# Re-timing the weight splits of a fused attention and MoE kernel, and giving up a spare PSUM bank for a transpose

**Profile.** How to read it: one execution, slowest core, us unless ns; L and a number is a source line. 1 busy time by engine, 2 the same in 40 slices (tenths; PEclk the granted TensorE clock), 3 DMA queues, 4 the chain that set the end, 5 groups by cost and what they waited for, 6 DMA issues and landing times.

```text
span 720.8 us, 15010 instructions
## 1 busy us (share of the span) xinstructions
PE 703.4 (98%) x5139; PEld 645.7 (90%) x5140; DVE 322.9 (45%) x595; ACT 295.2 (41%) x697; POOL 128.1 (18%) x191
## 2 busy tenths in 40 slices
PE   5979999999999999999999999999999999999997
PEld 5979999999999999999999999878888888888885
DVE  3467654312235425441221558845456554562211
ACT  4567554422145435542211253434446544552121
POOL 6134120110020112110000001222222222222211
PEclk9999999999999999999999999999999999999999
DMA  9858221320012141113301023846265753511110
GB/s 299 258 176 271 74 68 37 104 88 1 1 66 60 32 153 56 56 45 134 145 1 44 2 85 126 274 165 224 78 224 182 234 186 124 191 34 44 32 44 30
DMA packets 48062, 80.13 MB, mean 111 GB/s; under 512 B 5325, under 2 KB 29901, under 8 KB 48016
## 3 DMA queue, kind: packets, MB, share of 16 engines
q1 hardware_dynamic: 42976, 64.01, 27.7%
q0 software_dynamic: 5040, 15.47, 6.1%
HBM read 70.03 MB, written 10.49 MB: 112 GB/s over the span
## 4 chain that ended last, share of the span: by engine, by line
PE 96%; ACT 1%; DVE 1%; DMA 0%; issue 0%; POOLq 0%; ACTq 0%; DVEq 0%
PE bank L471 28%; PE bank L473 27%; PE bank L472 27%; PE bank L557 3%; PE bank L708 3%; PE bank L528 2%; PE bank L544 2%; PE bank L686 1%; ACT prob L769 1%; PE bank L483 1%; PE bank L668 1%; DMA w3r<-in_w3T 0%; PE bank L511 0%; PE bank L507 0%; DVE w3l L993 0%; PE bank L505 0%
## 5 line engine op out<-in xcount | busy, mean ns | idle before, releaser
L471 PE MATMUL bank<-Wh,abh 128*128 128x272 f32 (+1 forms) x288 | 83.4, 290 | 0.0
L473 PE MATMUL bank<-Wh,abl 128*128 128x272 f32 (+1 forms) x288 | 82.0, 285 | 0.0
L472 PE MATMUL bank<-Wl,abh 128*128 128x272 f32 (+1 forms) x288 | 81.8, 284 | 0.0
L1059 DVE TENSOR_TENSOR wbuf<-raw,wbuf 128x1024 f32 (+1 forms) x64 | 75.3, 1221 | 12.8 <-ACT wbuf L841 12.6
L1376 POOL TENSOR_TENSOR prob<-prob,rec 128x384 f32<-128x384 f32 x48 | 47.2, 1003 | 181.0 <-DVE rec L983 181.0
L1257 DVE TENSOR_TENSOR hTl<-bank,hTh 128x512 fp32r<-128x512 f32 x44 | 28.4, 686 | 96.4 <-ACT hTh L899 92.7
L471 PE MATMUL bank<-wbuf,hTh 128*128 (+1 forms) x176 | 70.7, 402 | 0.6 <-issue 0.6
L471 PE MATMUL bank<-wbuf,xsTh 128*128 (+1 forms) x176 | 70.4, 400 | 0.0
L769 ACT ACTIVATE prob<-prob,nmx 128x128 f32<-128x128 f32 x144 | 55.9, 390 | 32.6 <-DVE nmx L975 32.6
L473 PE MATMUL bank<-wbuf,hTl 128*128 (+1 forms) x176 | 68.8, 391 | 0.0
L473 PE MATMUL bank<-wbuf,xsTl 128*128 (+1 forms) x176 | 68.6, 390 | 0.0
(11 more groups left out here) (199 smaller groups left out, 1452.0 us busy)
## 6 DMA issues: line engine op xcount, KB each, us to landing
raw<-in_expert_w SPq DMA_DIRECT2D x64, 512.0 KB, 4.5
qT<-in_qT SPq DMA_DIRECT2D x24, 192.0 KB, 3.1
kT<-in_kT SPq DMA_DIRECT2D x24, 192.0 KB, 3.6
x_rows<-x_sb POOLq DMA_DIRECT2D x18, 256.0 KB, 2.3
w3r<-in_w3T SPq DMA_DIRECT2D x8, 512.0 KB, 5.0
wo<-in_w_out SPq DMA_DIRECT2D x8, 256.0 KB, 6.9
woT<-in_w_outT SPq DMA_DIRECT2D x4, 512.0 KB, 7.1
vA<-in_v SPq DMA_DIRECT2D x16, 128.0 KB, 2.1
```

The lines of the kernel that those rows point to most:

```text
L471: pe.matmul(dst, lh, rh, start=first, stop=False)
L472: pe.matmul(dst, lh, rl, start=False, stop=False)
L473: return pe.matmul(dst, ll, rh, start=False, stop=last)
L1059: dve.tensor_tensor(wbuf[:, bass.ds(wcol(e, part, 1, c * PC), PC)], raw[part * NP1 + c][:, :], f32(wbuf[:, bass.ds(wcol(e, part, 0, c * PC ...
```

**Old kernel.**

| what | before |
|---|---|
| median of 3 runs | 722.35 us (721.11 to 722.52) |
| profiled execution's own time | 722.52 us |
| its span | 720.8 us |
| TensorE busy | 703.4 us, 98% |
| VectorE busy | 322.9 us, 45% |
| ScalarE busy | 295.2 us, 41% |
| GpSimd busy | 128.1 us, 18% |

**Reference program.**

```python
# q, k, v: (4, 8, 576, 64); x: (2304, 512)
rel = pos[:, None] - pos[None, :]
scores = where((rel >= 0) & (rel < 64), q @ k.T / 8, -1e9)   # band of 64 keys
attn = softmax(scores) @ v
x = attn.transpose(0, 2, 1, 3).reshape(2304, 512)
h = ((x @ w1) * (x @ w2)) @ w3            # w1, w2: (512, 1024), w3: (1024, 1024)
x = h @ w_out                             # (1024, 512)
# then top-1 routing over 8 experts, relu MLP (512 -> 1024 -> 512), two gates
```

**Patch.** It moves the high and low splits of the w3 slices one step earlier, and on VectorE puts them before the softmax sums. It moves most w1 and w2 splits one step later and reorders the loads, so that the loads of w3 come before others. Transposes always use banks 5 and 4, and therefore the third score of each batch waits for the copy of the first transpose out of bank 5; one wait on `o_lo` goes.

```diff
--- before.py
+++ after.py
@@ -253,7 +253,7 @@
                     for j in range(NGRP)] for odd in range(2)]
         unit_of = lambda p: divmod(p, NGRP)
         score_bank = lambda h: bank[5 + 2 * h]
-        turn_bank = lambda p, h: bank[4] if h else bank[5] if p else bank[6]
+        turn_bank = lambda h: bank[5 - h]
         buf_of = lambda p, h: p % 2 * 2 + h
         stat = lambda p, h: slice(buf_of(p, h) * 3, buf_of(p, h) * 3 + 3)
         stats = lambda p: slice(p % 2 * 6, p % 2 * 6 + 6)
@@ -318,12 +318,7 @@
             return i - 3 if i in (3, 4) else weighed(i - 2) if i > 4 else None
 
 
-        def w3_step(i):
-            it, n = w_order[i - 1]
-            return it + 3 if i >= 1 and n == 1 and it + 3 < KF else None
-
-
-        w12_steps = [3, 5, 7, 9] + list(range(10, len(w_order) - 2))
+        w12_steps = [4, 6, 8] + list(range(10, len(w_order) - 1))
         assert len(w12_steps) == 2 * KD
 
 
@@ -413,30 +408,31 @@
                 sp.wait_ge(o_done, u * NGRP - NGRP + j + 1)
                 load_v(u, j)
 
-            for j in range(NGRP):
-                load_qk(0, j)
+            load_qk(0, 0)
+            load_qk(0, 1)
+            load_qk(0, 2)
+            load_w3(3)
             load_v(0, 0)
             load_w12(0)
+            load_w3(4)
+            next_qk(1, 0)
             load_v(0, 1)
             load_w12(1)
-            load_v(0, 2)
-            load_w3(3)
-            next_qk(1, 0)
-            load_w3(4)
+            load_w3(5)
             next_qk(1, 1)
             next_qk(1, 2)
-            load_w3(5)
             load_w12(2)
+            load_v(0, 2)
             load_w12(3)
             next_v(1, 0)
             load_w3(6)
             load_w12(4)
+            next_v(1, 1)
             load_w12(5)
-            next_v(1, 1)
+            load_w3(7)
+            next_v(1, 2)
             load_w12(6)
-            load_w3(7)
             load_w12(7)
-            next_v(1, 2)
             with sp.Fori(2, UNITS // 2) as u:
                 for j in range(NGRP):
                     next_qk(u, j)
@@ -515,7 +511,7 @@
             def score(b, p):
                 G = b * NP + p
                 u, j = unit_of(p)
-                copied = b * NP if p <= 2 else G - 1
+                copied = G if p == 0 else G - 1
                 pe.wait_ge(qk_in[j], (b * (PAIRS // 2) + u + 1) * (16 * 2))
                 if copied > 0:
                     pe.wait_ge(pt_ok, 2 * copied - 1)
@@ -536,12 +532,10 @@
                 pe.wait_ge(masked, 2 * min(G + 2, (b + 1) * NP))
                 if G > 0:
                     pe.wait_ge(pt_ok, 2 * G)
-                if G > 0 and p == 0:
-                    pe.wait_ge(o_lo, G)
                 for h in range(2):
                     pe.wait_ge(p_ok, 2 * G + h + 1)
                     for i in range(3):
-                        mm = pe.transpose(turn_bank(p, h)[:, i * P:(i + 1) * P], prob[buf_of(p, h)][:, i * P:(i + 1) * P], ident[:, :])
+                        mm = pe.transpose(turn_bank(h)[:, i * P:(i + 1) * P], prob[buf_of(p, h)][:, i * P:(i + 1) * P], ident[:, :])
                     mm.then_inc(pt_done, 1)
 
             def value(b, p):
@@ -771,7 +765,7 @@
 
             def turn_out(b, p, h):
                 act.wait_ge(pt_done, 2 * (b * NP + p) + h + 1)
-                act.activation(pT[buf_of(p, h)][:, :], turn_bank(p, h)[:, 0:3 * P], ACT.Copy).then_inc(pt_ok, 1)
+                act.activation(pT[buf_of(p, h)][:, :], turn_bank(h)[:, 0:3 * P], ACT.Copy).then_inc(pt_ok, 1)
 
             def value_hi(b, p, parity):
                 act.wait_ge(o_done, b * NP + p + 1)
@@ -828,8 +822,8 @@
                     hi_w3(2)
                 if i == 1:
                     hi_wo(1)
-                if w3_step(i) is not None:
-                    hi_w3(w3_step(i))
+                if n == 1 and it + 3 < KF:
+                    hi_w3(it + 3)
                 if fold_scored(i) is not None:
                     exps(0, fold_scored(i))
                 if i in w12_steps:
@@ -999,12 +993,13 @@
                 dve.tensor_tensor(wl[:, ws], wr[:, ws], f32(wh[:, ws]), ALU.subtract).then_inc(w12_lo, 1)
 
             def weight_splits(i):
+                it, n = w_order[i]
                 if i == 0:
                     lo_w3(2)
                 if i == 1:
                     lo_wo(1)
-                if w3_step(i) is not None:
-                    lo_w3(w3_step(i))
+                if n == 1 and it + 3 < KF:
+                    lo_w3(it + 3)
                 if i in w12_steps:
                     lo_w12(w12_steps.index(i))
 
@@ -1030,10 +1025,10 @@
                     dve.wait_ge(const_ok, 1)
 
                 def own():
+                    if i >= 1:
+                        weight_splits(i - 1)
                     if fold_weighed(i) is not None:
                         weigh(0, fold_weighed(i))
-                    if i >= 1:
-                        weight_splits(i - 1)
                     first, end = PARTS[n]
                     dve.wait_ge(W_hi, w_count(it, n))
                     ws = slice(it * WXC + first, it * WXC + end)
```

**Outcome.** Change in run time: +0.89%.

| what | before | after |
|---|---|---|
| median | 721.84 us (721.11 to 722.52, 4 runs) | 728.49 us (726.80 to 729.26, 4 runs) |
| ratio to before | | 1.0089, 95% interval 1.0065 to 1.0112 |
| profiled execution's own time | 722.52 us | 728.52 us |
| its span | 720.8 us | 726.7 us |
| TensorE busy | 703.4 us | 704.1 us |

What follows compares the result with a forecast made beforehand. TensorE was taken to bound the prologue and each batch's third score. The terms summed to about +5 to +7 us; it took +4.5, since landings vary from 3.2 to 6.0 us, giving 726.8 us, range 721.5 to 731.5.

Steps and rivals of the forecast that it cites:

- The first gap: Third score of the first batch: TensorE idles 4.5 us while ScalarE waits for slice 3 of w3, with copies queued behind.
- The slow clock behind the gap: After the stall before the third score, TensorE probably loses clock again, costing 2.2 us.
- The later gaps in the prologue: Scores behind steps 6, 8 and 10: slices 5, 6 and 7 stall TensorE 1.5 us on average, sum +4.5.
- What was removed: First use of slice 3 of w3: 3.6 us idle plus 2.2 us slow clock, 5.8 us that may go.
- The bank: Third score in the three later batches now waits for a pT copy: 0.3 us each, +1.
- +0.9: Around slice 3: new 4.5 us idle and 2.2 us slow clock about replace the 5.8 us removed.
- +4.5: Prologue scores behind steps 6, 8 and 10: the summed stalls for slices 5, 6 and 7.
- +1: Three later batches: the third score's wait for the pT copy, 0.3 us each.
- +0.5: The w1/w2 splits end one step later, costing at most this many us.
- The path to the other side: w3 loads land in some 3.2 us, clock does not fall: 721.0 us; faster overall had chance 0.10.

**Why the prediction was right.**

The forecast was 726.8 us, slower; the measured time is 728.49 us beside 721.84 us before. The main cause is the early split of w3 on ScalarE. With the w3 splits alone put back one step later the kernel took 719.27 us, 9.2 us less, and the idle time of TensorE before scores fell from 9.4 to 1.9 us.

**ScalarE waits for a load with work behind it.** The prediction said that ScalarE would take up a w3 slice right after the copy of the matmuls that release the slice's load, and that its in-order queue would hold back the exponentials and pT copies. This holds: the trace after shows 5.56 us of idle ScalarE before the first such split, and 2.87, 1.89 and 1.75 us before those of slices 5, 6 and 7. The Trainium skill, "TensorE: Matmul & The Clock Gate", section "Architectural detail: the array is 16× 32×32, not 1× 128×128", calls ScalarE's and VectorE's queues strict FIFO; the trace agrees, since exponentials whose inputs were written by 33.5 us started only at 37.37 us, behind the split at 36.41 us. The Trainium skill, "DMA: Bandwidth & Descriptors", section "Rules for kernel authors", advises to issue a load early and to wait on its semaphore late; the change kept the issue behind the same matmuls, since they release the buffer, and moved only the wait forward.

**The first gap was mis-sized.** Forecast were 4.5 us before the third score; 5.4 were measured. The load landed 5.9 us after issue and not 5.0, with value and w2 loads queued right behind it; with the loads in the order of before it landed after 4.8 us and the gap was 4.3 us. The slow clock behind the gap was put at 2.2 us and took 2.9 in the profiled execution: 6.0 us at a mean clock of 0.51. Two of the five executions had a higher mean clock (0.998 and not 0.995) and were the fastest, 726.80 and 727.82 us.

**The later gaps in the prologue were over-sized.** Forecast were 1.5 us each, 4.5 in all; 0.78, 0.97 and 0.87 were measured, 2.6 in all. These loads landed after 3.3 to 3.5 us, less than the 5.0 us of the page's median, from which the prediction worked; in the kernel before single w3 loads of the same stretch took 3.2 to 6.0 us.

**What was removed.** The prediction counted 3.6 us of waiting for slice 3 and 2.2 us of slow clock, by taking all 24 matmuls of the step at 0.21 us apart. In the trace of before about 15 of them are that far apart, and the stage table gives 1.7 us for the clock ((1 - 0.71) x 5.8). The prediction also said that TensorE idles only once between 26 and 81 us; there is a second wait, 0.7 us at 27 us, in both kernels. With the early split and the bank change both taken out, the rest of the change gained 4.85 us (717.21 beside 722.06 us), so the gain was real and was overpaid. Two sources are shown: VectorE's new order alone gave 718.68 us, the later w1/w2 splits alone 720.03 us, both beside 721.75 us. The prediction credited VectorE's order and the earlier split of w3, and gave the later w1/w2 splits no gain. That the earlier split was not needed for it is shown by the same 717.21 us: there the wait for slice 3 is 0.2 us with the split one step later.

**The bank.** Forecast were 0.3 us in each of the three later batches; the trace shows 0.30 us three times. With the w3 splits one step later, the shared bank costs 2.1 us (719.27 beside 717.21 us); the traces show 1.4 us of it, 0.5 before the third score of the prologue and 0.9 in the later batches. With the early split it costs 4.7 us (728.49 beside 723.82 us): then the third score waits for a pT copy that stands behind ScalarE's wait, and TensorE stops for 5.4 us there instead of 3.0 us one score later. The scores behind steps 6, 8 and 10 waited for a pT copy before the change already, so their gaps come from the early split alone.

**The sum and the forecast.** The prediction's own terms add up to 6.9 us (+0.9, +4.5, +1 and +0.5); it then took 4.5 us. The measured 6.65 us is near the sum, but partly by luck: the later gaps were put 1.9 us too high, and against that the first gap with its slow clock was put 1.6 us too low and the time removed 0.5 us too high, which made the sum smaller. The path to the other side, short landings and no slow clock, needed both: the later loads did land after 3.3 to 3.5 us, but the first took 5.9 us and the clock fell. (Its time, 721.0 us, is 721.2 by its own terms.)

**Alternatives that fell.** The load order put back to that of before left 727.48 us. The bank wait as the whole cause would have given 718 us or less with the first pair's transposes in bank 6; it gave 723.82 us, with a gap of 3.0 us one score later.

**What stays open.** The five items of idle time and clock (slice 3 with its slow clock, the third score with its slow clock, the three later scores of the prologue, the first chunk, the later batches) add up to 7.1 us where the medians differ by 6.65 and the spans by 5.9. The kernel before had another gap of 0.6 us that isn't there after; what makes it was not tried. What the new load order adds to the gain of 4.85 us was not run by itself; the two parts that were run gained 3.1 and 1.7 us.

**What to carry to other kernels.**

A split or copy that starts with a wait for a load belongs in its engine's queue at the place where the load has landed, not where it becomes possible; everything behind it, here the copy that TensorE needs next, pays for the wait. One step later cost nothing here: the wait for slice 3 was still only 0.2 us. Before moving such an item forward, compare the landing time of that very load with the step length, not the median of all loads. A buffer that is shared between two uses costs little while its copy is prompt (0.3 us in each later batch), and most when something else delays the copy (4.7 us in all beside the early split).

**What was not expected of the hardware.**

TensorE's clock, read from the granted clock behind each long gap of the profiled executions: behind idle gaps of 3.0, 3.6 and 4.3 us, with TensorE busy up to the gap, it fell to the lower of its two levels for a few microseconds and cost 1.7 us each time (0.61 over 4.4 us, 0.71 over 5.8 us, and 0.59, 0.50 and 0.97 over 1.6, 2 and 2 us); behind the gap of 5.4 us it cost 2.9 us (0.51 over 6.0 us). With gaps of 1.9 and 2.0 us as the longest behind the kernel's start, it stayed at 1.00 in the profiled executions. In others of the same two kernels it seems to have fallen: two of seven and five of ten had a mean granted clock of 0.997, and the latter five took 1.2 us longer than the rest (720.7 beside 719.6 us). So shortening a gap can give back more than its length, but not in every execution: VectorE's order took 1.8 us off the wait and 3.1 us off the median. The Trainium skill, "TensorE: Matmul & The Clock Gate", section "What's actually happening", says that the clock has only two levels, 1.2 and 2.4 GHz; the trace of before agrees, since matmuls of 256 columns followed each other at about 0.21 us in the slow stretch and at about 0.12 us around it.

The granted clock is not to be relied on at the start of these traces. The stage table of before shows 1.00 from 0 to 26 us, but matmuls of 256 columns started 0.21 us apart there from 9.70 to 12.90 us, as in the slow stretch:

```profile
0.00:10.00 10.00, 2.35 (x11) 2.40 (x13) 3.95 (x6) 4.88 (x7) 6.91 (x21) 1.00 0.81 250
10.00:26.00 16.00, 16.00 (x131) 15.87 (x133) 5.93 (x9) 4.96 (x8) 3.97 (x18) 1.00 1.09 357
```

```profile
12.26 0.41 PE L471 MATMUL bank<-xTl,w3h 128*128 128x256 f32 x1
12.48 0.41 PE L472 MATMUL bank<-wol,w3h 128*128 128x256 f32 x1
12.69 0.41 PE L473 MATMUL bank<-xTl,w3l 128*128 128x256 f32 x1
```

The 512 KB loads of w3 for slices 3 to 7 landed 5.9, 5.6, 3.3, 3.5 and 3.3 us after issue in the changed kernel, and 4.8, 3.2, 3.6, 3.2 and 3.7 us after it with the loads in the order of before. So the order and what is queued beside a load moved single landings by up to 2.4 us, about as much as all of the later gaps in the prologue together (2.6 us), while the medians differ by 1.0 us (728.49 and 727.48 us), inside the overlap of the two intervals.
